# The first layer's routing: one test of 128 pivots and one of eight candidates in each phase, VectorE searching on alone, three rotating work banks

### Which function is being tuned?

```python
def _moe_ref(x, w_gate, w1, w2):          # x 3072 x 320, 8 experts, hidden 1024
    cap = N // E                           # 384 rows for each expert
    logits = x @ w_gate
    order = np.argsort(-logits.flatten())
    for idx in order:                      # greedy, best (token, expert) pair first
        tok, e = idx // E, idx % E
        if assigned[tok] >= 0 or counts[e] >= cap:
            continue
        assigned[tok] = e
        counts[e] += 1
    for e in range(E):
        mask = assigned == e
        out[mask] = np.maximum(x[mask] @ w1[e], 0.0) @ w2[e]
```

### What was edited?

- A phase has one test of 128 pivots and then one of the eight largest row maxima below the upper bound (`compare_few`, `count_few`). The first phase has two tests of 128. The second test counts against 384 and against 385 at once; a weight of powers of four tells whether exactly one expert has exactly 384 tokens at the largest candidate that reached, which ends the phase exactly and makes the count of ties (`totals`) unnecessary.
- If it doesn't end so, VectorE alone goes on in `search()`, a loop of some ninety instructions without TensorE. TensorE has no loop and no register load left.
- The pivots are copied from PSUM by ScalarE (`pivot_row`) and compared from SBUF.
- Up and down products rotate over three banks, the transposes over two; waits and the places of the routing pieces between the products are moved.
- The routing's constants are made by GpSimd in the attention's prologue instead of at the layer's start; the padding writes no longer wait for them.

```diff
@@ attention, GpSimd
             nc.gpsimd.tensor_tensor(col[:, :], ig, m[:, :], ALU.subtract).then_inc(pg, 1)
+            routing_constants()
             pool.wait_ge(G_done, 1)
@@ routed_layer
-        p_T, p_up, p_down, p_s, p_a, p_b = bank[0], bank[1:3], bank[3:5], bank[5], bank[6], bank[7]
+        p_T, p_W, p_s, p_a, p_b = bank[0:2], bank[2:5], bank[5], bank[6], bank[7]
...
+        def up_bank(e, f):
+            return work((FT + CT) * e + f)
+        def down_bank(e, j):
+            return work((FT + CT) * e + FT + j)
@@ ScalarE
+            def pivot_row(k, t=0):
+                act.wait_ge(piv_psum, test(k, t) + 1)
+                nc.scalar.activation(prow[:, :], p_a[:, 0:P], ACT.Copy).then_inc(prow_done, 1)
@@ VectorE
+            def first_bound(k, t=0):
+                dve.wait_ge(reach_psum, test(k, t) + 1)
+                V.tensor_tensor_reduce(scr[:, :], prow[:, :], p_b[:, P:2 * P], 1.0, upper[:, :], ALU.add, ALU.min, upper[:, :])
+                d()
+                below(upper[:, :])
+                V.drain().then_inc(pivots_ready, 1)
+            def compare_few(k):
+                dve.wait_ge(piv_psum, test(k + 1, 0))
+                V.max(cand[:, :], p_a[:, 0:P])
+                d()
+                V.tensor_tensor(above8[:, :, :], cand[:, :].unsqueeze(1).to_broadcast([P, NT, C8]),
+                                v[:, :].unsqueeze(2).to_broadcast([P, NT, C8]), ALU.is_le).then_inc(above8_ready, 1)
+            def reached_few(k):
+                dve.wait_ge(cnt_psum, test(k + 1, 0))
+                V.tensor_scalar(reach8[:, 0, :], counts8, float(CAP), None, ALU.is_ge)
+                V.tensor_scalar(reach8[:, 1, :], counts8, float(CAP + 1), None, ALU.is_ge).then_inc(reach_ready, 1)
+            def bounds(k):
+                dve.wait_ge(reach_psum, test(k + 1, 0))
+                V.tensor_scalar(bar[:, :], codes8, 0.5, BIG, ALU.is_lt, ALU.mult)
+                d()
+                V.tensor_tensor_reduce(fresh8[:, :], bar[:, :], codes8, 1.0, 4 * BIG, ALU.add, ALU.min, code[:, :])
+                V.tensor_tensor_reduce(scr[:, 0:C8], cand[:, :], bar[:, :], 1.0, -4 * BIG, ALU.subtract, ALU.max, lower[:, :])
+                d()
+                V.tensor_scalar(bits[:, :], powers[:, :], code[:, :], None, ALU.not_equal, ALU.min, accum_out=missed[:, :])
+                V.tensor_scalar(bar[:, :], powers[:, :], code[:, :], None, ALU.is_le, ALU.add, accum_out=star[:, :])
+                d()
+                dve.reg_load(go, missed[0:1, 0:1].bitcast(I32))
...
+            def search():
...
                 with dve.While(lambda: dve.snap(go) > 0):
-                    for i in range(AC):
-                        compare(i)
-                    reached()
-                    bounds()
-                    decide()
+                    below(upper[:, :])
...
+            choices()
+            for t in range(2):
                 for i in range(AC):
-                    compare(i)
+                    compare(0, i, t)
+                reached(0, t)
+                first_bound(0, t)
+            compare_few(0)
+            reached_few(0)
+            bounds(0)
+            search()
+            close(0)
...
                 if e + 1 < NE:
                     row_tile(e + 1, 0)
                 if k:
-                    decide()
-                    more()
-                    close(k)
+                    bounds(k)
+                if e:
+                    places(e - 1, e - 1, slice(0, CT), p_s[:, 32:32 + CT * NE])
                 if e + 1 < NE:
                     row_tile(e + 1, 1)
                 if k:
-                    listed_tokens(k)
-                    if k < NE - 2:
-                        next_pivots()
-                    else:
+                    search()
+                    close(k)
+                    if k == NE - 2:
                         remaining(NE - 1)
                 if e + 1 < NE:
                     row_tile(e + 1, 2)
@@ TensorE
-            def decide():
-                pe.wait_ge(flag_ready, pe.snap(rnd) + 1)
-                pe.sem_inc(pe_carry, 1)
-                pe.reg_load(go, flag[0:1, 0:1])
-                pe.reg_add(rnd, rnd, 1)
-            def more():
-                with pe.While(lambda: pe.snap(go) > 0):
...
+            def count_few(k):
+                pe.wait_ge(above8_ready, k + 1)
+                for j in range(NT):
+                    mm = T.matmul(counts8, choice[:, :, j], above8[:, j, :], start=j == 0, stop=j == NT - 1)
+                mm.then_inc(cnt_psum, 1)
...
+                    if f == 5 and k:
+                        count(k)
+                    if f == 6:
...
                         if k:
+                            codes(k)
+                    if f == 7 and k:
+                        pivots(k, 1)
...
-                        if (j, f) == (0, 6) and k:
-                            codes()
-                        if (j, f) == (1, 1) and e + 1 < NE:
+                        if (j, f) == (0, 2) and k:
+                            count_few(k)
+                        if (j, f) == (0, 4) and e:
+                            ranks(e - 1)
+                        if (j, f) == (0, 6) and k:
+                            codes_few(k)
+                        if (j, f) == (0, 7) and e + 1 < NE:
                             row_tile(e + 1, 0)
-                        if (j, f) == (1, 4) and k:
-                            any_inside()
-                        if (j, f) == (1, 6) and e + 1 < NE:
+                        if (j, f) == (1, 3) and e + 1 < NE:
                             row_tile(e + 1, 1)
-                        if (j, f) == (1, 7) and k:
-                            decide()
-                            more()
-                        if (j, f) == (2, 2) and e + 1 < NE:
+                        if (j, f) == (1, 7) and e + 1 < NE:
                             row_tile(e + 1, 2)
```

More of the change, by code:

```diff
@@ L621, in routed_layer @@
         choice = sb("choice", [P, NE, NT], BF)
[L622 to L635, removed]
-        order_i = sb("order_i", [1, NE], I32)
+        pivot, lower, upper, upper_b, star, star_sum, code, missed = (
+            sb(n, [P, 1]) for n in ("pivot", "lower", "upper", "upper_b", "star", "star_sum", "code", "missed"))
@@ new lines, in routed_layer @@
+        prow, scr = sb("prow", [P, P]), sb("scr", [P, P])
+        above, above8 = sb("above", [P, NT, P], BF), sb("above8", [P, NT, C8], BF)
+        reach, reach8 = sb("reach", [NE, P], BF), sb("reach8", [NE, 2, C8], BF)
+        cand, bar, bits = (sb(n, [P, C8]) for n in ("cand", "bar", "bits"))
+        dead, closing = sb("dead", [P, NT]), sb("closing", [P, NE])
+        same, listed = sb("same", [P, NT]), sb("listed", [P, NT])
+        order_i = sb("order_i", [1, NE], I32)
+        sq, sqT = sb("sq", [P, 2, 32]), sb("sqT", [P, 2, 32])
@@ new lines, in routed_layer @@
+        top8, four = sb("top8", [P, C8]), sb("four", [32, 4, C8])
+        cnt, tot = sb("cnt", [P, NE, C8]), sb("tot", [P, NE, C8])
+        part, part4 = sb("part", [P, 2]), sb("part4", [32, 4, 2])
+        digits, code8, fresh8 = sb("digits", [P, C8, NE]), sb("code8", [P, C8]), sb("fresh8", [P, C8])
+        tie, tie_rank, full = sb("tie", [P, NT]), sb("tie_rank", [P, NT]), sb("full", [P, 1])
+        row, row_sum, lim = sb("row", [32, P]), sb("row_sum", [32, P]), sb("lim", [P, 1])
+        ones_row = sb("ones_row", [32, P])
@@ new lines, in search @@
+                    d()
+                    V.tensor_reduce(cnt[:, :, :], prod, AX.X, ALU.add)
+                    d()
+                    V.transpose(sqT[:, :, :].rearrange("p m i -> p (m i)"), cnt[:, :, :].rearrange("p e c -> p (e c)"))
+                    d()
+                    V.tensor_reduce(part[:, :], sqT[:, :, :], AX.X, ALU.add)
+                    d()
+                    for b in range(4):
+                        V.tensor_copy(part4[:, b, :], part[32 * b:32 * (b + 1), :])
+                    d()
@@ new lines, in search @@
+                    d()
+                    V.tensor_tensor(bits[:, :], bits[:, :], tot[:, :, 0], ALU.mult)
+                    V.scalar_tensor_tensor(tie[:, :], v[:, :], lower[:, :], same[:, :], ALU.is_equal, ALU.mult)
+                    d()
+                    V.tensor_reduce(full[:, :], bits[:, :], AX.X, ALU.add)
+                    V.tensor_tensor_scan(tie_rank[:, :], one_t[:, :], tie[:, :], 0.0, ALU.mult, ALU.add)
+                    d()
+                    V.tensor_copy(sq[:, 0, :], tie_rank[:, NT - 1:NT].to_broadcast([P, 32]))
@@ new lines, in search @@
+                    d()
+                    V.transpose(sqT[:, 0, :], sq[:, 0, :])
+                    d()
+                    for b in range(4):
+                        V.tensor_copy(row[:, 32 * b:32 * (b + 1)], sqT[32 * b:32 * (b + 1), 0, :])
+                    d()
+                    V.tensor_tensor_scan(row_sum[:, :], ones_row[:, :], row[:, :], 0.0, ALU.mult, ALU.add)
+                    d()
```

(154 more changed lines are left out.)

391 lines of the change are left out of this document (173 added, 218 removed).

### What did one profiled run look like?

One profiled execution on the slowest core, in us unless ns is written; L12 is line 12 of the kernel. 1 busy time (PEld: TensorE's weight loads), 2 busy tenths in 40 slices (PEclk: granted clock), 3 DMA queues, 4 the chain that ended last, 5 costly groups with the idle time before them and its releaser, 6 DMA issues. The chain is left out here.

```text
span 862.6 us, 17103 instructions
## 1 busy us (share of the span) xinstructions
PE 735.3 (85%) x5098; PEld 673.4 (78%) x5098; DVE 530.1 (61%) x1630; ACT 290.3 (34%) x756; POOL 401.4 (47%) x549
## 2 busy tenths in 40 slices
PE   0899999996326897796958979999899999999997
PEld 0799999995116776674847879997699999999996
DVE  5479999985675654455666454546355456564662
ACT  4222222220023341142413334463245254253541
POOL 6567788883042634252623446765042313441441
PEclk9999999997556998697988789999999999999999
DMA  8857776733442322232113233447471606624510
GB/s 272 189 145 193 188 188 189 195 98 108 125 133 73 93 89 71 97 90 74 55 59 97 89 97 93 141 137 215 155 249 38 196 11 188 204 83 127 190 33 18
DMA packets 99641, 109.59 MB, mean 127 GB/s; under 512 B 39053, under 2 KB 83726, under 8 KB 99568
## 3 DMA queue, kind: packets, MB, share of 16 engines
q1 hardware_dynamic: 88384, 84.27, 33.9%
q0 software_dynamic: 4080, 12.61, 4.6%
q10 hardware_dynamic: 7104, 11.80, 4.2%
HBM read 89.45 MB, written 20.02 MB: 127 GB/s over the span
## 5 line engine op out<-in xcount | busy, mean ns | idle before, releaser
L535 POOL TENSOR_TENSOR parts_w2l<-all_w,parts_w2h 128x320 fp32r<-128x320 f32 x128 | 111.0, 893 | 144.5 <-ACT parts_w2h L522 144.1
L595 DVE SCALAR_TENSOR_TENSOR l_hl<-bank,l_hh 128x384 fp32r<-128x384 f32 (+1 forms) x168 | 83.0, 494 | 120.8 <-ACT l_hh L591 120.5
L591 ACT ACTIVATE l_hh<-bank 128x384 fp32r<-128x384 f32 (+1 forms) x168 | 74.0, 440 | 186.0 <-PE bank L576 185.4
L572 PE MATMUL bank<-l_xh,parts_w1h 128*128 128x384 f32 x256 | 93.9, 367 | 14.8 <-DVE l_xh L565 11.7
L573 PE MATMUL bank<-l_xl,parts_w1h 128*128 128x384 f32 x256 | 89.3, 349 | 0.0
L574 PE MATMUL bank<-l_xh,parts_w1l 128*128 128x384 f32 x256 | 89.0, 348 | 0.0
L529 POOL TENSOR_TENSOR parts_w1l<-all_w,parts_w1h 128x384 fp32r<-128x384 f32 x64 | 62.5, 1004 | 37.3 <-ACT parts_w1h L515 37.3
L1354 PE MATMUL bank<-parts_w2h,l_hh 128*128 128x320 f32 x192 | 73.6, 383 | 7.3 <-issue 7.3
L582 PE MATMUL bank<-parts_w2h,l_hh 128*128 128x320 f32 x232 | 74.5, 321 | 0.0
L584 PE MATMUL bank<-parts_w2h,l_hl 128*128 128x320 f32 x232 | 71.6, 309 | 0.0
L583 PE MATMUL bank<-parts_w2l,l_hh 128*128 128x320 f32 x232 | 71.5, 308 | 0.0
(11 more groups left out here) (257 smaller groups left out, 1898.9 us busy)
## 6 DMA issues: line engine op xcount, KB each, us to landing
all_w<-in_moe_w SPq DMA_DIRECT2D x16, 1024.0 KB, 5.3
all_w<-in_moe_w SPq DMA_DIRECT2D x10, 1280.0 KB, 6.2
all_w<-in_moe_w SPq DMA_DIRECT2D x32, 256.0 KB, 6.2
all_w<-in_moe_w ACTq DMA_DIRECT2D x6, 1280.0 KB, 7.5
att_kT<-in_kT SPq DMA_DIRECT2D x24, 256.0 KB, 2.8
att_qD<-in_qT SPq DMA_DIRECT2D x48, 128.0 KB, 3.1
att_qT<-in_qT SPq DMA_DIRECT2D x24, 256.0 KB, 3.2
rows<-parts_pad SPq DMA_DIRECT2D x8, 483.0 KB, 7.0
```

Of the source, the lines that this page charges most:

```text
L535: ops.tensor_tensor(sh.w2l[:, r, p, :], sh.w2[:, p, :], sh.w2h[:, r, p, :].bitcast(FP), ALU.subtract).then_inc(sh.w2_low, 1)
L572: T.matmul(dst, sh.w1h[:, r, k, f], xh[:, k, :], start=k == 0, stop=False)
L591: return nc.scalar.activation(hh, src, ACT.Relu)
L595: return nc.vector.scalar_tensor_tensor(hl, src, 0.0, hh.bitcast(FP), ALU.max, ALU.subtract)
```

### How long did it take before?

| | before |
|---|---|
| time, median of 3 runs | 853.35 us (853.29 to 853.5) |
| span of the profiled execution | 862.6 us |
| TensorE busy | 735.3 us (85%) |
| VectorE busy | 530.1 us (61%) |
| ScalarE busy | 290.3 us (34%) |
| GpSimd busy | 401.4 us (47%) |
| last attention matmul of TensorE begins | 205.36 us |
| first up product of the first expert | 267.89 us |
| rounds in the seven phases (count of L1192) | 11 |

### What was expected?

TensorE's in-order stream, stopping for routing answers with its clock falling behind each stop, was taken as the bound. Gains 30 + 22 + 8 + 10 - 5 = 65 us, so 853 - 65 = 788 us, range 768 to 818 us.

### What happened to the run time?

The kernel now needs 5.6% less time.

The changed kernel takes 807.37 us (median of 4 runs, 805.27 to 807.54) against 853.42 us (4 runs, 853.29 to 855.39): a ratio of 0.9439, with a 95% interval of 0.9393 to 0.9484, or 46 us. The forecast was 788 us, 65 us less than before, with a range of 768 to 818 us.

A forecast was written before the change was run, and what follows sets the result against it.

The forecast's parts named there:

- The extra rounds: Inside experts' products: three further search rounds, each holding TensorE about 10 us, go if the eight candidates hold the closing value; 30 us.
- The idle time of experts 1 to 4: TensorE's 41 us idle from 310 to 525 us: 30 us go with the rounds, 8 us with other waits.
- other waits: TensorE's remaining idle inside experts' products: the second bank for transposes and the moved pieces win 8 us.
- The clock: TensorE from 310 to 525 us: busy 173.85 us would be about 146 at full clock; 22 of 28 us won.
- The give-back: Loss of 5 us for row tiles waiting behind the longer close on VectorE and for constants in the prologue.
- The start: Layer's start: flag round trips, tie count and part of a 10.20 us wait go; net 10 us, constants' 2 included.
- The rival: Routing phases: candidates mostly miss, VectorE searches on, skipping the loop costs waits; about 865 us, chance of slower 0.04.

### Why the kernel got faster, and why by less than forecast

The kernel got 46 us faster (853.4 to 807.4 us), and the largest single part is what the forecast named: the three extra rounds of the threshold search, in which TensorE stopped in the middle of an expert's products, are gone, as eight candidates ended every phase. With those rounds taken out of the kernel before it ran 829.8 us instead of 852.7, 23 us less; with one such round put back into each of three experts the changed kernel ran 834.9 us instead of 807.4, 27.5 us more. So they are worth 23 to 28 us in timed runs, with the half clock that follows each of them, which is half of the gain or somewhat more. Why the trace of the former run shows 37 us less in experts 1 to 4 isn't settled; its clock was higher in the profiled run than in the timed ones.

The second part is the start of the layer, 61.0 us before and 50.3 us after by the traces. The third is expert 4 (experts counted from 0), which had no extra round: its stage fell from 47.1 to 35.8 us and its clock rose from 0.82 to 0.98. With only the rounds taken out of the kernel before it took 42.7 us, so some 7 of these 11 us come from the other moves; which of them isn't shown. In experts 1 to 3 the other moves won next to nothing: against the kernel before without its extra rounds, these stages took 120.9 instead of 122.6 us in sum, since new stops ate what the moved pieces won. That trace has the higher clock just told of, so the comparison is rough. The last expert got 6.2 us longer.

Point by point:

- **The extra rounds, forecast 30 us: right in mechanism.** The forecast took 10 us of TensorE for each round, and the trace before has 10.2, 10.5 and 10.8 us. But it put the clock behind them into a term of its own, and in timed runs rounds and clock together are worth 23 to 28 us.
- **The idle time of experts 1 to 4, forecast to fall by 38 us of 41 (30 for the rounds, 8 for other waits): this step failed.** It fell from 41.2 to 23.0 us, 18 us. Two things were wrong in it. First, TensorE is busy for 9.7 of the 31.4 us of the three rounds, so they held 22 us of idle time and other waits 20 us, not 11. Second, the forecast looked only at waits that the change removes, and gave 5 us for all that it adds. TensorE now stops 4.34, 5.34 and 4.86 us in experts 1 to 3 for the next phase's first pivots, which it spreads in the third down tile while VectorE hasn't closed the phase; 1.03 us in each of the four for the ranks of the routing to the second layer, which were moved ahead of where VectorE is done with them; and 2.18 us at the end of expert 4 for the token list. That is 21 of the 23 us that are left.
- **The clock, forecast 22 us: somewhat too large.** Over experts 1 to 4 TensorE's busy time fell from 161.3 to 133.7 us, 27.6 us, at stage clocks of 0.92 to 0.98 instead of 0.80 to 0.90. With the 9.7 us of the rounds' own matmuls taken off, some 18 us are left for the clock, an estimate that takes the other matmuls as equal.
- **The give-back, forecast 5 us for row tiles and for the constants in the attention.** The constants show no cost: with the same late rise of the clock, the last attention matmul begins at 205.36 us in the kernel before and at 204.97 us in a changed one. What was given back is another thing: in the last expert the stop for the ranks is 4.87 us, because VectorE splits eight pieces of the second layer's weights first (4.21 us), and that stage went from 29.1 to 35.3 us. The two experts ahead of it got 1.4 us longer together. The forecast had no term for the last three experts.
- **That the stops for pivots and ranks are the shortfall is shown by a run.** With two pieces put back where they stood before, the places behind the phase's close and the ranks in the third down tile (in the last expert, the second), the kernel took 785.2 us, 22 us less, beside the 788 us of the forecast. That this meets the forecast is not mere luck: there experts 1 to 4 are 58.8 us shorter than before by the trace (30.5 us busy, 28.3 us idle), where rounds, clock and other waits were forecast at 60. One at a time the pieces gave less: the places alone 799.9 us, with runs from 798.8 to 811.5, the ranks of the last expert alone 802.9 us. The ranks of the other six experts were moved back only in the run with both, so what each piece is worth isn't shown. There the two experts without a phase went from 30.6 and 30.7 us at a clock of 0.95 and 0.94 to 29.3 and 27.9 us at 1.00.
- **The start, forecast 10 us: 10.7 us by the traces.** Of it 1.9 us lie ahead of the first pivots, where the forecast had 2 us for the constants. The forecast had part of a stop of 10.20 us for VectorE go, and little of it did: 8.88 us in the changed kernel, behind one VectorE instruction of 8.01 us. What went is the flag's round trips and the count of ties: the first phase's two tests of 128 are 7.8 and 7.2 us apart from pivots to pivots, where a round took 11.5 us, and the tests of eight came in.
- **The rival, that the eight candidates miss and the jump over the long search loop costs waits like the one of 10.20 us: it didn't happen.** No phase searched on, and without the loop in the program the kernel took 803.8 us, 3.5 us less.

### What carries over to other kernels?

Taking an engine out of a loop that another engine drives pays twice, for the round trips and for the clock behind them. But when pieces of such a chain are moved between the products of an engine that works in order, list for each moved piece when its input is ready by the trace, in every stage that uses the same position, the last one too: here misplaced stops of 1 to 5 us and the clock behind them cost 22 of 68 us that were to be had. A piece that unblocks the in-order engine (the close) goes ahead of one that only a DMA waits for (the places); that alone gave 7.5 us, in runs that spread over 9 us. And a round's length is not its idle time: here a third of each was TensorE's own matmuls, and a sum that counts the whole as idle leaves too little for the other waits.

### What did the runs show of the hardware that was not expected?

One VectorE instruction on 24 elements per partition took 8.01 us instead of 0.24. It ended with the last of eight GpSimd instructions that ran back to back from 233.31 to 240.94 us; before, a like one of 7.27 us ended at 258.45 us and GpSimd's eight at 258.41 us; without the search loop, one of 7.99 us ended at 239.92 and the eight at 239.88 us. The Trainium skill, "SBUF — State Buffer", section "Who interferes with whom", says that VectorE and GpSimd share a pair of ports as an exclusive lock, which the loser waits for. The three traces agree in that one of the two engines waits, and show more than one instruction's wait: the small instruction ended only with the whole train of eight. In the two traces of the changed kernel its start is marked 0.34 and 0.32 us ahead of the first of the eight, so which engine came first can't be read from them. That the port is the cause was not isolated by a run.

The same shows in small inside the experts. In the changed kernel the additions of the places run while GpSimd splits weights, and took 477 ns in the mean; moved behind the close, it is 162 ns. But then two of the close's own instructions, of 0.14 and 0.22 us at their shortest, ran beside the splits and took 0.83 and 0.91 us in the mean, and TensorE's stop for the close stayed at 3 us. VectorE's groups of instructions, first of the changed kernel, then of the run with both pieces back (busy us, mean ns):

```profile
L1165 DVE TENSOR_TENSOR tok_seen<-tok_seen,l_choice 128x8 bf16<-128x8 bf16 x24 | 11.5, 477 | 1.0
```

```profile
L1071 DVE TENSOR_SCALAR l_closing<-tok_order,l_star 128x8 f32<-128x8 f32 x6 | 5.5, 911 | 0.0
L1073 DVE TENSOR_TENSOR l_star_sum<-l_star_sum,l_star 128x1 f32<-128x1 f32 x6 | 5.0, 830 | 0.0
L1165 DVE TENSOR_TENSOR tok_seen<-tok_seen,l_choice 128x8 bf16<-128x8 bf16 x24 | 3.9, 162 | 1.0
```

The attention, of which the change touches only GpSimd's constants, differed by 8.6 us between two profiled runs of the changed kernel with one step moved between them, by when the clock first rose; a profiled span is not to be read as a gain before its stages are cut out.
